# Gate products in column tiles, substitution ahead of the transposition, first loads dealt anew: a fused delta-rule and two-layer expert kernel

### What does this kernel compute?

```python
# 1. delta rule, B=4, H=8, S=768, D=48, float32
k_n = k / (norm(k, axis=-1) + 1e-06)
for t in range(S):
    y[:, :, t] = einsum('bhd,bhde->bhe', q[:, :, t], state)
    v_old = einsum('bhde,bhd->bhe', state, k_n[:, :, t])
    state += beta_t * einsum('bhd,bhe->bhde', k_n[:, :, t], v[:, :, t] - v_old)
# 2. x = y as (3072, 384); 8 experts, one for each token by argmax
logits = x @ w_gate;  e_idx = argmax(logits)
gate_w = softmax(logits)[e_idx];  eom = sigmoid(x @ w_output_gate)
out[mask] = gate_w * eom[mask, e] * (relu(x[mask] @ w1[e]) @ w2[e])     # F=1024
# 3. a second layer, 4 experts, all tokens through all, weighted by domain_probs
out += p[:, e:e+1] * (relu(x @ w1[e]) @ w2[e])                          # F=1024
```

### Which lines change?

The gate product of a chunk is three 128x16 by 128x256 products. They were accumulated in one place (16 partitions); now each goes on its own to a column tile of 32, and the transposition back becomes a product with a 0/1 matrix that also adds the three parts. From chunk c=1 on, VectorE's first five substitution columns stand ahead of its wait for the blocks of `Y` (`blocks_turned`), and `position_taken` behind the states. On SyncE, the write of the inverse is a function of its own, ahead of the loads of q; in the prologue the loads of kt, q, k, probs and the padding are dealt in another order, and half of the block writes of chunk 2 go to ScalarE's queue. `keep_warm` alternates between two column ranges of bank 7.

```diff
--- before.py
+++ after.py
@@ -79,13 +79,15 @@
 
 
 
-        NCONST = 128 + 128 + 2 * 64 + 6
+
+        NCONST = 128 + 128 + 2 * 64 + 6 + 2 * NE
         const_sb = place("const_sb", [128, NCONST])
         ident = const_sb[:, 0:128]
         strict_up = const_sb[:, 128:256]
         strict_half = const_sb[:, 256:384]
         marks16 = const_sb[:, 384:388]
         marks32 = const_sb[:, 388:390]
+        gate_sums = const_sb[0:32 * KD, 390:390 + 2 * NE]
         ones = place("ones", [128, 128])
         strict_r = place("strict_r", [128, 128], f32r)
         ones_r = place("ones_r", [128, 128], f32r)
@@ -139,7 +141,7 @@
         minus_gain = place("minus_gain", [128, NC, NPAIR])
         rows_st = place("rows_st", [128, NST, NP, RW])
         xT_gate = place("xT_gate", [128, KD, NP, 128])
-        logits_T = place("logits_T", [2 * NE, NP, 128])
+        logits_T = place("logits_T", [32 * KD, NP, 128])
         HB = BS // 2
         PITCH = HB * BS + HB
         gram = place("gram", [128, 2, 2 * PITCH])
@@ -485,11 +487,13 @@
                 sp.dma_start(gram[:, n % 2, 0:BS * BS], gram_blocks[n % 2].rearrange("u h j i -> (u h) (j i)"))\
                   .then_inc(gram_in[n % 2], 16)
 
-            def blocks_in(n):
+            def inverse_written(n):
                 if n:
                     sp.wait_ge(substituted, n + 1)
                     sp.dma_start(inverse_blocks[n % 2].rearrange("u h j i -> (u h) (j i)"), inverse[:, n % 2, 0:BS * BS])\
                       .then_inc(inverse_out, 16)
+
+            def blocks_in(n):
                 sp.wait_ge(inverse_out, 16 * (n + 1))
                 sp.wait_ge(y_clear, n + 1)
                 for u in range(NU // 2 if n == 0 else 0, NU):
@@ -514,27 +518,30 @@
             load_k(2, 1)
             blocks_written(1, NU // 2, NU)
             blocks_out(1)
+            inverse_written(0)
             blocks_in(0)
+            load_kt(3, 0)
+            load_kt(3, 1)
             load_vt(0, 0)
             load_vt(0, 1)
-            load_kt(3, 0)
-            load_kt(3, 1)
             load_k(3, 0)
             load_k(3, 1)
             load_q(2, 0)
             load_q(2, 1)
             sp.dma_start(wg[:], gates).then_inc(wg_in, 16)
-            blocks_in(1)
+            load_q(3, 0)
+            load_q(3, 1)
+            sp.dma_start(p_sb[:], probs).then_inc(p_in, 16)
+            load_k(4, 0)
+            load_k(4, 1)
+            inverse_written(1)
             load_kt(4, 0)
             load_kt(4, 1)
-            load_q(3, 0)
-            load_q(3, 1)
-            blocks_written(2, 0, NU)
+            blocks_in(1)
+            blocks_written(2, NU // 2, NU)
             blocks_out(2)
             load_vt(1, 0)
             load_vt(1, 1)
-            load_padding()
-            sp.dma_start(p_sb[:], probs).then_inc(p_in, 16)
             for c in range(NC):
                 if c == NC - 1:
                     sp.wait_ge(w1_split, 1)
@@ -550,7 +557,7 @@
                     load_kt(c + 5, 1)
                 if c + 3 < NC:
                     blocks_written(c + 3, 4, 6)
-                if c + 4 < NC:
+                if c and c + 4 < NC:
                     load_k(c + 4, 0)
                 if c + 3 < NC:
                     blocks_written(c + 3, 6, NU)
@@ -560,27 +567,30 @@
                 if c + 1 < NC:
                     sp.wait_ge(y16_mm, c + 2)
                 expert_ahead(c, 2)
-                if c + 4 < NC:
+                if c and c + 4 < NC:
                     load_k(c + 4, 1)
                 if c == 2:
                     sp.wait_ge(cleared, 2)
                 front_rows(c - 2)
+                if c == 1:
+                    load_padding()
                 sp.wait_ge(read_mm, 2 * c + 2)
                 expert_ahead(c, 3)
+                if c + 2 < NC:
+                    inverse_written(c + 2)
+                if c + 4 < NC:
+                    load_q(c + 4, 0)
+                    load_q(c + 4, 1)
                 if c + 2 < NC:
                     blocks_in(c + 2)
                 if c + 1 < NC:
                     sp.wait_ge(y32_mm, c + 2)
                 expert_ahead(c, 4)
-                if c + 4 < NC:
-                    load_q(c + 4, 0)
                 if c + 2 < NC:
                     load_vt(c + 2, 0)
                 if c + 1 < NC:
                     sp.wait_ge(e_mm, 2 * c + 2)
                 expert_ahead(c, 5)
-                if c + 4 < NC:
-                    load_q(c + 4, 1)
                 if c + 2 < NC:
                     load_vt(c + 2, 1)
 
@@ -793,8 +803,9 @@
                 return range(NH * p, NH * p + NH)
 
             def keep_warm(count, b=7):
-                for _ in range(count):
-                    mul(bank[b][:, 0:128], ones[:], ones[:])
+                for i in range(count):
+                    cols = slice(128 * (i % 2), 128 * (i % 2) + 128) if b == 7 else slice(0, 128)
+                    mul(bank[b][:, cols], ones[:], ones[:])
 
             def loads_of(n):
                 return 32 * (n // NKQ + 1) + (32 if n >= NKQ and n % NKQ == 0 else 0)
@@ -926,8 +937,7 @@
                     pe.wait_ge(lg_ok, c)
                     pe.wait_ge(rank_read, min(c, NC - 2))
                 for m in range(KD):
-                    last = pe.matmul(bank[7][0:2 * NE, 0:NP * 128], wg[:, m, :], xT_gate[:, m].rearrange("q p n -> q (p n)"),
-                                     start=(m == 0), stop=(m == KD - 1))
+                    last = mul(bank[7][32 * m:32 * m + 2 * NE, 0:NP * 128], wg[:, m, :], xT_gate[:, m].rearrange("q p n -> q (p n)"))
                 last.then_inc(lt_mm, 1)
 
             def ranks(c, b, col):
@@ -945,7 +955,7 @@
             def gates_back(c):
                 pe.wait_ge(lt_ok, c + 1)
                 for p in range(NP):
-                    last = pe.transpose(bank[7][:, 256 + 16 * p:272 + 16 * p], logits_T[:, p, :], ident[0:2 * NE, 0:2 * NE])
+                    last = mul(bank[7][:, 256 + 16 * p:272 + 16 * p], logits_T[:, p, :], gate_sums)
                 last.then_inc(lg_mm, 1)
 
             pe.wait_ge(ones_ok, 1)
@@ -1223,7 +1233,7 @@
                 act.wait_ge(r_ok, 2 * n + 2)
                 for u in range(NU // 2):
                     rows, cols = slice(BS * u, BS * u + BS), slice(BS * (u % 4), BS * (u % 4) + BS)
-                    act.dma_start(gram_blocks[n, u].rearrange("h j i -> j h i"), R[rows, n, :, cols]).then_inc(gram_out[n], 16)
+                    act.dma_start(gram_blocks[n % 2, u].rearrange("h j i -> j h i"), R[rows, n, :, cols]).then_inc(gram_out[n % 2], 16)
 
             def first_in():
                 act.wait_ge(inverse_out, 16)
@@ -1284,7 +1294,7 @@
                 act.wait_ge(lt_mm, c + 1)
                 if c >= 1:
                     act.wait_ge(lg_mm, c)
-                act.copy(logits_T[:].rearrange("e p n -> e (p n)"), bank[7][0:2 * NE, 0:NP * 128]).then_inc(lt_ok, 1)
+                act.copy(logits_T[:].rearrange("e p n -> e (p n)"), bank[7][0:32 * KD, 0:NP * 128]).then_inc(lt_ok, 1)
 
             def logits_taken(c):
                 act.wait_ge(lg_mm, c + 1)
@@ -1315,12 +1325,13 @@
             level16_rows(0)
             first_in()
             level32_rows(0)
+            left16_taken(0)
             squares(3)
-            left16_taken(0)
             gram_scaled(2, 0)
             left32_taken(0)
             root(3)
             gram_scaled(2, 1)
+            blocks_written(2)
             level16_rows(1)
             level32_rows(1)
             def inverse_cleared(c):
@@ -1685,8 +1696,8 @@
             query_masked(1, 1)
             squares_summed(3)
             level32_taken(0)
+            query_masked(2, 0)
             key_lengths(3)
-            query_masked(2, 0)
             query_masked(2, 1)
             for c in range(NC):
                 ahead, onward, deep = c + 3 < NC, c + 1 < NC, c + 2 < NC
@@ -1699,15 +1710,18 @@
                     expert_chosen(c - 2)
                 delta_taken(c, 0)
                 delta_taken(c, 1)
-                if c >= 2:
-                    position_taken(c - 2, 7, 320)
+                if deep and c:
+                    for i in range(1, 6):
+                        substitute(c + 2, i)
                 if onward:
                     blocks_turned(c + 1)
                     state_taken(c, 0)
                     state_taken(c, 1)
+                if c >= 2:
+                    position_taken(c - 2, 7, 320)
                 if c + 4 < NC:
                     squares_summed(c + 4)
-                if deep:
+                if deep and not c:
                     for i in range(1, 6):
                         substitute(c + 2, i)
                 if ahead:
@@ -2030,13 +2044,14 @@
     half = _np.concatenate([upper[:C, :C], upper[:C, :C].reshape(C // 16, 16, C)[::-1].reshape(C, C)], axis=1)
     half = _np.concatenate([half, half])
     marks = [(ramp[:, None] % C // n == _np.arange(C // n)).astype(_np.float32) for n in (16, 32)]
```

(3 more changed lines are left out.)

### What did one profiled run look like?

How to read it: one execution, slowest core, us unless ns; L and a number is a source line. 1 busy time by engine, 2 the same in 40 slices (tenths; PEclk the granted TensorE clock), 3 DMA queues, 4 the chain that set the end, 5 groups by cost and what they waited for, 6 DMA issues and landing times.

```text
span 1427.5 us, 34280 instructions
## 1 busy us (share of the span) xinstructions
PE 1357.7 (95%) x12741; PEld 1240.2 (87%) x12742; DVE 1019.0 (71%) x1936; ACT 370.0 (26%) x883; POOL 376.8 (26%) x460
## 2 busy tenths in 40 slices
PE   7778989989999999998999999999999999999996
PEld 6777878878998999987999999999999999999995
DVE  5667767747566656668777777777777777777774
ACT  3556657632111110123111211121112111211120
POOL 1000101116263332556212121212131212121225
PEclk8999999999999999999999999999999999999998
DMA  6545454445243223100000000000000000000002
GB/s 145 118 91 123 114 123 102 121 144 175 81 150 102 84 100 111 47 11 12 23 12 18 15 22 11 19 15 22 11 18 15 22 11 17 16 22 11 11 28 105
DMA packets 101968, 85.54 MB, mean 60 GB/s; under 512 B 57521, under 2 KB 93489, under 8 KB 101873
## 3 DMA queue, kind: packets, MB, share of 16 engines
q1 hardware_dynamic: 84320, 51.42, 14.6%
q10 hardware_dynamic: 14480, 23.08, 4.9%
q0 software_dynamic: 3072, 9.71, 1.8%
HBM read 68.01 MB, written 16.18 MB: 59 GB/s over the span
## 4 chain that ended last, share of the span: by engine, by line
PE 77%; DVE 7%; DMA 6%; SPq 5%; issue 2%; ACT 1%; POOL 1%; another core or an unknown queue 0%; ACTq 0%; POOLq 0%; DVEq 0%
PE bank L1024 23%; PE bank L1026 23%; PE bank L1025 23%; PE bank L787 3%; SPq L497 3%; DMA inverse_blocks<-inverse 2%; PE bank L1060 2%; DMA kq_sb<-in_kq_dram 1%; POOL out_dram L781 1%; SPq L478 1%; DMA gram_blocks<-R 1%; PE bank L1031 1%; DMA kt_sb<-in_kt_dram 1%; DVE terms L1531 1%; SPq L434 1%
## 5 line engine op out<-in xcount | busy, mean ns | idle before, releaser
L1901 DVE SCALAR_TENSOR_TENSOR y_all<-bank,aux_all,y_all 128x384 f32<-128x384 f32 x360 | 217.9, 616 | 107.5 <-PE bank L1026 98.6
L1444 ACT ACTIVATE gTh<-sums 128x512 fp32r<-128x512 f32 x192 | 110.9, 625 | 614.4 <-PE bank L1026 610.6
L1886 DVE TENSOR_TENSOR sums<-bank,sums 128x512 f32<-128x512 f32 x336 | 223.6, 688 | 61.1 <-PE bank L1026 47.2
L1024 PE MATMUL bank<-v2h,gTh 128*128 128x384 f32 x768 | 257.3, 335 | 1.4 <-DVE y_all L1901 0.7
L1026 PE MATMUL bank<-v2h,gTl 128*128 128x384 f32 x768 | 257.2, 335 | 0.0
L1025 PE MATMUL bank<-v2l,gTh 128*128 128x384 f32 x768 | 256.9, 334 | 0.0
L664 POOL TENSOR_TENSOR w_split_sb<-w_raw,w_split_sb 128x384 fp32r<-128x384 f32 (+1 forms) x98 | 110.2, 1164 | 157.1 <-ACT w_split_sb L1398 145.1
L1024 PEld LDWEIGHTS bank<-v2h,gTh 128*128 128x128 f32 x768 | 144.2, 188 | 3.9 <-DVE y_all L1901 1.0
L1025 PEld LDWEIGHTS bank<-v2l,gTh 128*128 128x128 f32 x768 | 144.2, 188 | 1.8
L1026 PEld LDWEIGHTS bank<-v2h,gTl 128*128 128x128 f32 x768 | 144.1, 188 | 0.0
L1890 DVE SCALAR_TENSOR_TENSOR gTl<-sums,gTh 128x512 fp32r<-128x512 f32 x192 | 139.3, 766 | 5.2 <-ACT gTh L1444 1.9
(11 more groups left out here) (239 smaller groups left out, 2765.7 us busy)
## 6 DMA issues: line engine op xcount, KB each, us to landing
w_raw<-in_moe_w_dram ACTq DMA_DIRECT2D x13, 1536.0 KB
xs_in<-x_rows SPq DMA_DIRECT2D x31, 203.0 KB, 2.4
v_raw<-in_moe_w_dram SPq DMA_DIRECT2D x15, 384.0 KB, 3.1
kq_sb<-in_kq_dram SPq DMA_DIRECT2D x28, 192.0 KB, 3.9
kt_sb<-in_kt_dram SPq DMA_DIRECT2D x24, 196.0 KB, 3.4
vt_sb<-in_vt_dram SPq DMA_DIRECT2D x24, 192.0 KB, 4.0
vA_raw<-in_moe_w_dram SPq DMA_DIRECT2D x15, 256.0 KB, 2.6
kq_sb<-in_kq_dram SPq DMA_DIRECT2D x14, 256.0 KB, 5.1
```

Of the source, the lines that this page charges most:

```text
L1024: pe.matmul(dst, lh, rh, start=first, stop=False)
L1444: act.activation(sum_place(gTh, k), sums[:, SUM_TILE[k]], ACT.Relu).then_inc(g_hi, 1)
L1886: dve.tensor_tensor(out_, x, y, ALU.add).then_inc(sum_ok, 1)
L1901: dve.scalar_tensor_tensor(out=a, in0=src, scalar=share, in1=a, op0=ALU.mult, op1=ALU.add).then_inc(acc_ok, 1)
```

### How long did it take before?

| | us |
|---|---|
| median of 3 runs | 1422.82 |
| lowest, highest | 1416.44, 1423.29 |
| profiled execution, its own time | 1429.38 |
| its span in the profile | 1427.5 |
| PE busy | 1357.7 (95%) |
| DVE busy | 1019.0 (71%) |
| ACT busy | 370.0 (26%) |
| POOL busy | 376.8 (26%) |

### What did the forecast say?

The prediction took the first phase as nearly bound by TensorE. Gates 10, substitution order 4 and loads 5 us made 19 us at best; less 4 us for the DRAM round trip, 15 us, so 1408 us, between 1396 and 1421 us.

### What happened to the run time?

Faster: a run takes 0.95% less time than it did.

| | before | after |
|---|---|---|
| median, 7 runs each, us | 1422.82 | 1409.52 |
| lowest to highest, us | 1416.44 to 1423.82 | 1402.67 to 1411.67 |
| ratio after to before, 95% interval | | 0.9905 [0.9884, 0.9927] |
| span in the profile, us | 1427.5 | 1407.8 |

The kernel became faster by 0.95%, 13.3 us. The two profiled executions are 19.7 us apart: the one of before, 1429.38 us by its own time, lies above all seven timed runs of before. Shares are therefore taken from the ratios, and the traces are used for where a time stood.

What follows compares the result with a forecast made beforehand.

Steps and rivals of the forecast that it cites:

- The loads: TensorE's nine waits for kq, 14.8 us: q loads issued ahead of the wait for the inverse save a third, 5 us.
- The step that failed: First phase, TensorE nearly the bound: gate product in column tiles saves 0.9 us in each of 11 chunks, 10 us.
- The substitution columns ahead of VectorE's wait for `Y`: Chunk loop: the columns, 2.2 us a chunk, fill VectorE's wait, so inverse and next Y come earlier; 4 us.
- The 4 us taken off: Deducted from the 19 us sum: TensorE's shorter list meets the blocks' DRAM round trip, which stays as long.
- The rival: Chunk loop: column tiles do not overlap, q loads delay Y about 1 us; about 1432 us; slower by over 0.5%: 0.07.

### Why the time came out as forecast, and one step of the forecast did not

The forecast was 1408 us and the kernel took 1409.5 us (1422.8 us before), but the sum was made of the wrong parts.

**The main cause is the order in which SyncE issues its transfers.** The new lists of SyncE and ScalarE alone, put into the kernel before, took 1411.2 us where the kernel before took 1420.7 us on the same chip: ratio 0.9934 [0.9908, 0.9959], 9.4 us. With these lists alone put back in the changed kernel the ratio was 0.9972 instead of 0.9905, which is 9.5 us the other way. Both numbers agree. A third pair gives 6.5 us, with some 4 us either way: column tiles alone had 1.0002, column tiles and new lists, with VectorE's order as before, 0.9956.

The profiled executions, one of each kernel, agree and show where the time went. `X<-Y` is VectorE's transposition of a chunk's blocks, once in each chunk; from chunk 2 to the last lie nine periods.

| kernel | chunk 2 at, us | last chunk at, us | nine periods, us |
|---|---|---|---|
| before | 85.79 | 291.41 | 205.6 |
| before, new lists alone | 78.39 | 274.64 | 196.2 |
| before, column tiles alone | 86.26 | 289.69 | 203.4 |
| after | 80.39 | 273.62 | 193.2 |
| after, old lists | 85.19 | 290.38 | 205.2 |
| after, q loads of the loop put back | 77.80 | 281.40 | 203.6 |
| after, VectorE's old order | 79.33 | 276.05 | 196.7 |
| after, old gate product | 79.62 | 273.61 | 194.0 |

The four kernels with all of the new lists need 193 to 197 us for the nine periods, whatever the gates and VectorE's order are; the four others need 203 to 206 us. Each row is one execution; those of before and of the old lists put back were some 9 us slower than the medians of their kernels, so differences of a few us between rows say little.

The mechanism: before, SyncE wrote a chunk's inverse to DRAM, stood idle until the write had landed (from 192.90 to 197.70 us in one chunk, 24.3 us in ten waits from 60 to 300 us), issued the eight reads that bring it back into `Y` for 4.93 us, and only then the loads of q. TensorE's products waited for k and q for 14.8 us in nine waits: once 6.0 us for a late load of k in the prologue, and 8.8 us in eight more, nearly all for q. After, the prologue loads this k earlier, in the loop both halves of q go out in the idle time between the write and the reads, in 0.97 us, and 0.5 us of the wait is left. The Trainium skill, page "DMA: Bandwidth & Descriptors", section "Anatomy of one DMA — SWDGE (gpsimd) path", written for GpSimd's path, says that a wait on a semaphore is made by the issuing sequencer before dispatch. The trace agrees for SyncE: its list shows no issue from 193.24 to 197.70 us.

**Clock.** A wait can cost more than its own length. Before, TensorE stood for 2.62 and 0.84 us ahead of two products of one chunk; both then took 1.97 us instead of 1.15 us, and the granted clock was 0.66 from 206 to 216 us, so part of that stretch ran at 1.2 and not at 2.4 GHz. Not every such wait does this: after, 2.57 us of idle time ahead of the level product at 147.98 us were followed by 1.28 us and by a granted clock of 1.00. From 60 to 120 us the mean rose from 0.91 to 0.97, and from 120 to 300 us it is 1.00 after, where before it was 0.97, 0.94 and 1.00 in stretches of 60 us. The forecast did not count this. How much of the gain it makes was not measured by itself.

**The loads: 5 us forecast, 9.4 us found.** The forecast took a third of the 14.8 us, because some other transfer or chain would end the same stretch. That term was sized at about half: 14.3 of the 14.8 us of waits went, and nearly two thirds of them became shorter time.

**The step that failed: the gate product as the largest term, 10 us.** It was said that TensorE's list bounds the chunk, so that three products in column tiles (each to its own 32 partitions), 0.9 us shorter in each of 11 chunks, give 10 us. The column tiles do stream side by side: six instructions take 0.62 us instead of 1.47 us, which agrees with the Trainium skill, page "TensorEngine Tiling (Array Packing)", section "Key Properties", that tiles work independently. But, first, the product that adds the three parts takes 0.62 us where the transposition took 0.29 us, so 0.5 us remain, not 0.9 us. Second, even this brought nothing measurable. The column tiles alone in the kernel before gave a ratio of 1.0002 [0.9979, 1.0024], and with the gate product put back the changed kernel kept its 0.991 [0.9879, 0.9941]. In the former VectorE's wait for `Y` from 60 to 300 us rose from 14.3 to 19.5 us. TensorE was busy for 282 of the first 330 us, 85%, and what its shorter list freed became idle time ahead of products that need the blocks back from DRAM, or the loads. The forecast read the bound from one period with 0.57 and 0.96 us of idle time at its ends; another chunk of the same trace has 2.62 us at the same place.

**The substitution columns ahead of VectorE's wait for `Y`: 4 us forecast, 3 to 7 us found.** With VectorE's old order alone put back the ratio was 0.9956 [0.9937, 0.9974], 7 us above the changed kernel, with some 4 us either way. Two other pairs that differ in this order only: everything but the gate product (0.991) against the new lists alone (0.9934) gives 3.4 us, and the changed kernel with the old lists (0.9972) against the column tiles alone (1.0002) gives 4.3 us; neither can be told from nothing. In the profiled executions the nine periods are 3.5 and 2.2 us shorter with the new order where the new lists stand, and 1.8 us longer where the old lists stand. So a few us are likely and the size stays open. The mechanism came only in part: in the changed kernel the next inverse is written 10.7 us (mean) behind a chunk's transposition, against 11.6 us with the old order, so 0.9 of the 2.2 us show. From that write to the next transposition it took 10.9 us against 10.4 us, which gives half of this back. VectorE's wait for `Y` did not shrink: 15.6 us, against 14.3 us before and 13.9 us with the old order alone put back. The loop over DRAM is still what VectorE waits for.

**The 4 us taken off.** The forecast took them from its sum because the blocks' way over DRAM stays as long as it was. That pointed at the right limit, with the wrong consequence: this limit took away all of the gate term and nothing that can be shown of the others. That the total came out within 1.5 us is luck, errors that cancel: 10 us too much for the gates, against 4.4 us too little for the loads and 4 us taken off.

**The rival** that q loads ahead of the block reads would delay `Y` does not show: with the new lists alone the time from the write of an inverse to the next transposition is 10.1 us (mean), as before. In the changed kernel, with VectorE's order new as well, it is 10.9 us, and the median time from the write to its landing is 3.5 us against 2.9 us.

**Prologue or loop.** With the loop's order of loads alone put back, the ratio was 0.9964 [0.9933, 0.9995], and TensorE waited for k and q for 10.4 us again, though chunk 2 still started its transposition at 77.8 us (85.8 us before). So both parts act. In the profiled executions the new lists alone bring chunk 2 forward by 7.4 us and shorten the nine periods behind it by 9.4 us. With only the loop's q loads put back those periods take 203.6 us instead of 193.2 us, so in these executions most of what the loop gains comes from the place of the q loads. The intervals of the timed runs do not fix the shares: the loop's q loads are worth some 3 to 14 us by them.

### What carries over to other kernels?

An issuing engine that waits for a write to land before it may read it back is idle for that time: put into this gap the transfers that need nothing of it, above all those that a matmul will wait for next. An engine that is 95% busy over a whole kernel can be 85% busy in the phase that a change acts on, and a high share alone does not make it the bound; before counting a shorter list as gain, look at several periods for what ended its last wait, and expect no gain where that was another engine's chain. Work that is moved ahead of an existing wait need not shorten the wait: where the wait is one leg of a loop, look at how much sooner the next turn of the loop starts.

### What did the runs show of the hardware?

- Three 128x16 by 128x256 float32 products in three column tiles, with different moving data, overlap for the most part: six instructions in 0.62 us, each recorded with 384 ns, against 1.47 us at 379 ns each when they accumulate in one place.
- A product with a 0/1 matrix in place of a transposition doubled the instructions (4 instead of 2 for two tiles), and its weight load took 190 ns for 96 partitions against 135 ns for 16.
- A wait of 2.62 us in the midst of dense work was followed by products at 1.97 instead of 1.15 us and by a granted clock of 0.66 over 10 us; a wait of 2.57 us in the changed kernel was followed by 1.28 us and a granted clock of 1.00.
- A write of 128 KB to DRAM took 1.7 to 4.8 us from issue to landing before (median 3.1 us), and an issuing queue that waits for it issues nothing in that time.
- SyncE needed 3.8 to 5.0 us to issue the eight reads of 16 KB each.
